# First pair of token blocks: weight low parts by two tiles, a semaphore for the halo, an earlier softmax shift, stores by sequence

**Profile.** The page is one execution under the profiler, slowest core; times in us unless marked ns, Lnnn a source line. Parts: engine busy times, 40 slices in busy tenths (PEclk is TensorE's granted clock), DMA queues, the critical chain, the costliest instruction groups (busy, mean ns, idle before and its releaser), DMA issues.

```text
span 1149.2 us, 33881 instructions
## 1 busy us (share of the span) xinstructions
PE 1129.2 (98%) x13504; PEld 1114.5 (97%) x13504; DVE 786.9 (68%) x1419; ACT 665.2 (58%) x1273; POOL 784.3 (68%) x530
## 2 busy tenths in 40 slices
PE   7899999999999999999999999999999999999997
PEld 5799999999999999999999999999999999999997
DVE  7877766677767677666776767667676676666664
ACT  3555655656656556555655656556566556565554
POOL 5995987678675787757777576786757877576000
PEclk9999999999999999999999999999999999999999
DMA  9013031311303122031311213112031310211100
GB/s 239 10 43 99 28 82 31 97 41 41 81 16 97 41 78 60 22 75 41 97 41 41 70 27 97 41 55 74 22 83 41 89 49 26 63 41 41 43 15 15
DMA packets 57833, 65.97 MB, mean 57 GB/s; under 512 B 8399, under 2 KB 50895, under 8 KB 55883
## 3 DMA queue, kind: packets, MB, share of 16 engines
q1 hardware_dynamic: 57803, 65.55, 21.9%
HBM read 41.14 MB, written 24.38 MB: 57 GB/s over the span
## 4 chain that ended last, share of the span: by engine, by line
PE 95%; POOL 2%; DVE 2%; DMA 0%; ACT 0%; issue 0%; SPq 0%; DVEq 0%; POOLq 0%; ACTq 0%
PE sums L749 47%; PE work L719 15%; PE work L730 14%; PE work L731 9%; PE work L720 8%; PE sums L752 2%; POOL pool_prod L261 1%; POOL pool_acc L263 1%; DVE stage L644 1%; DMA x_first<-x_dram 0%; DVE g_lo L561 0%; POOL pool_acc L254 0%; DVE w_out L626 0%; DVE work L556 0%; ACT g_hi L460 0%
## 5 line engine op out<-in xcount | busy, mean ns | idle before, releaser
L749 PE MATMUL sums<-w_out,g_hi 64*128 64x384 f32 x4096 | 684.8, 351 | 3.7 <-DVE g_lo L561 3.3
L752 PE MATMUL sums<-w_out,g_lo 64*128 64x192 f32 x4096 | 635.8, 247 | 1.2 <-issue 1.2
L749 PEld LDWEIGHTS sums<-w_out,g_hi 64*128 64x128 f32 x4096 | 593.8, 184 | 8.5 <-DVE g_lo L561 4.8
L752 PEld LDWEIGHTS sums<-w_out,g_lo 64*128 64x128 f32 x4096 | 591.7, 187 | 0.0
L556 DVE SCALAR_TENSOR_TENSOR work<-relu,work 128x512 f32<-128x512 f32 x512 | 331.2, 692 | 300.3 <-ACT relu L455 299.5
L455 ACT ACTIVATE relu<-work 128x512 f32<-128x512 f32 x512 | 279.5, 601 | 314.8 <-PE work L731 311.3
L460 ACT CAST g_hi<-work 128x512 fp32r<-128x512 f32 x512 | 300.7, 587 | 82.3 <-DVE work L556 79.6
L561 DVE TENSOR_TENSOR g_lo<-work,g_hi 128x512 fp32r<-128x512 f32 x512 | 330.2, 687 | 14.1
L263 POOL TENSOR_TENSOR pool_acc<-pool_acc,pool_prod 128x768 f32<-128x768 f32 x155 | 288.3, 1860 | 0.0
L261 POOL TENSOR_TENSOR pool_prod<-x_in,w_soft 128x768 f32<-128x768 f32 x150 | 233.7, 1558 | 0.2
L719 PE MATMUL work<-xt_a,w_in 64*128 64x512 f32 x762 | 221.8, 397 | 3.4 <-DVE g_lo L561 2.3
(11 more groups left out here) (61 smaller groups left out, 1001.4 us busy)
## 6 DMA issues: line engine op xcount, KB each, us to landing
x_in<-x_dram SPq DMA_DIRECT2D x60, 336.0 KB, 5.7
turned_dram<-stage SPq DMA_DIRECT2D x30, 384.0 KB, 2.3
out_dram<-x_first SPq DMA_DIRECT2D x120, 96.0 KB, 1.8
stage<-turned_dram SPq DMA_DIRECT2D x120, 64.0 KB, 2.0
stage<-turned_dram SPq DMA_DIRECT2D x120, 32.0 KB, 1.8
w_raw<-weight_gen_dram SPq DMA_DIRECT2D x60, 56.0 KB, 5.9
w_out_raw<-moe_w_out_dram SPq DMA_DIRECT2D x1, 1152.0 KB, 14.4
x_first<-x_dram SPq DMA_DIRECT2D x2, 384.0 KB, 6.0
```

Source lines behind the costliest of these rows:

```text
L749: nc.tensor.matmul(t.sums[n][:, 0:2 * D], t.g_hi[rows, m % G_SLOTS, n * P:(n + 1) * P], t.w_out[rows, j, :], start=(j == 0 and part == 0), ...
L752: ins = nc.tensor.matmul(t.sums[n][:, D:2 * D], t.g_lo[rows, m % G_SLOTS, n * P:(n + 1) * P], t.w_out[rows, j, 0:D], start=False, stop=las ...
```

**Timings so far.**

| | us |
|---|---|
| time, median of 3 (range) | 1151.33 (1150.45 to 1151.61) |
| profiled execution: time, span | 1150.99, 1149.2 |
| TensorE matmul busy | 1129.2 (98%), clock granted 0.999 |
| VectorE busy | 786.9 (68%) |
| ScalarE busy | 665.2 (58%) |
| GpSimd busy | 784.3 (68%) |

**Computes.**

```python
w = softmax(weight_gen, axis=-1)                       # (4, 4096, 8, 7)
x_pad = zeros(6 tokens) ++ x                           # the halo, per sequence
attn[b, s, h, :] = sum_k w[b, s, h, k] * x_pad[b, s + k, h, :]   # 24 features a head
h = attn.reshape(16384, 192) @ w_in                    # w_in 192 x 2048
g = h * clip(h + 3, 0, 6) / 6
out = g @ w_out                                        # w_out 2048 x 192
```

**Modification.** The splits are made in groups of four, then six times two tiles (SPLITS is 7), each piece of w_in one duo ahead of its use and of w_out with it a duo later; TensorE waits for the piece that it needs. The halo's two transfers have a semaphore of their own. The shift of the second softmax runs on GpSimd before tap 5 in place of tap 6, its exp after duo 3 in place of 2, its sum after duo 4 in place of 3. A store is issued per sequence, when that sequence's chunk is staged, over all 128 partitions, and not per token over 32.

```diff
-GROUPS = TILES // EARLY
-TILES_OF = [slice(g * EARLY, (g + 1) * EARLY) for g in range(GROUPS)]
+SPLITS = 1 + (TILES - EARLY) // 2
+TILES_OF = [slice(0, EARLY)] + [slice(2 * d, 2 * d + 2) for d in range(2, 1 + SPLITS)]
...
-SECOND_MAX_AT, SECOND_EXP_AT, SECOND_SUM_AT = 1, 2, 3
+SECOND_MAX_AT, SECOND_EXP_AT, SECOND_SUM_AT = 1, 3, 4
...
-SPLIT_TAP = 6
+SPLIT_TAP, SHIFT_TAP = 6, 5
...
+def w_in_pieces(d):
+    return max(d, 1)
+def w_out_pieces(m):
+    return max(m // 2, 1)
+def splits_after(d):
+    return [g for g in (d + 1,) if g < SPLITS], [g for g in (d,) if 1 <= g < SPLITS]
...
     def store(q, half):
-        sp.wait_ge(s.out_staged, 2 * GT * q + GT * (half + 1))
-        for n in range(GT):
-            start = (half * GT + n) * D + q * PAIR_X
-            sp.dma_start(bass.AP(dram.out.tensor, start, [[TOKENS * D, RUNS], [S * D, B], [1, D]]),
-                         t.out_stage[n * FB:(n + 1) * FB, half, :]).then_inc(s.stored[half], 16)
+        for b in range(B):
+            sp.wait_ge(s.out_staged, 2 * GT * q + GT * half + b + 1)
+            sp.dma_start(bass.AP(dram.out.tensor, b * S * D + half * GT * D + q * PAIR_X,
+                                 [[D, GT], [TOKENS * D, RUNS], [1, D]]),
+                         t.out_stage[:, half, b * D:(b + 1) * D]).then_inc(s.stored[half], 16)
...
     attend(nc.gpsimd, t, t.x_first, t.pool_prod, t.pool_acc, 1, s.pool_step, 0, s.attn_ready,
-           before_tap=lambda: softmax_shift(1))
+           before_tap=lambda: softmax_shift(1), tap=SHIFT_TAP)
...
-    dve.wait_ge(s.x0_loaded, 16 * X0_DMAS)
+    dve.wait_ge(s.halo_loaded, 16 * HALO_DMAS)
     dve.wait_ge(s.halo_zeroed, 1)
     for k in range(K):
+        if k == HALO - GT + 1:
+            dve.wait_ge(s.x0_loaded, 16)
...
-    splits = {0: [(w_in_lo, 1), (w_out_lo, 1)], 1: [(w_in_lo, 2)], 2: [(w_out_lo, 2)],
-              3: [(w_in_lo, 3)], 4: [(w_out_lo, 3)]}
     for d in range(FIRST_DUO + DUOS):
+        if d == TRANSPOSE_DUO:
+            x_lo_first(1, turned_pair(t), turned_b)
+        for_in, for_out = splits_after(d - 1)
+        for group in for_in if d else []:
+            w_in_lo(group)
+        for group in for_out:
+            w_out_lo(group)
         duo(0, d, first=True)
-        for split, group in splits.get(d, []):
-            split(group)
...
# TensorE, in place of the waits for whole groups:
+        if d < HALF_DUOS:
+            pe.wait_ge(s.w_in_lo, w_in_pieces(d))
...
+        if in_first_round(q) and d <= SPLITS + 1:
+            pe.wait_ge(s.w_out_lo, w_out_pieces(2 * d - 2))
```

More of the change, by code:

```diff
@@ L29 @@
 N = P * GT
-X0_DMAS = 3
+HALO_DMAS = 2
 ATTN_STEPS = 2 * K - 2
@@ L39 @@
 EARLY = 4
-GROUPS = TILES // EARLY
-TILES_OF = [slice(g * EARLY, (g + 1) * EARLY) for g in range(GROUPS)]
-COLS_OF = [slice(g * EARLY * P, (g + 1) * EARLY * P) for g in range(GROUPS)]
+SPLITS = 1 + (TILES - EARLY) // 2
+TILES_OF = [slice(0, EARLY)] + [slice(2 * d, 2 * d + 2) for d in range(2, 1 + SPLITS)]
+COLS_OF = [slice(P * tiles.start, P * tiles.stop) for tiles in TILES_OF]
 LOADS = [(TILES_OF[0], COLS_OF[0]), (slice(EARLY, TILES), slice(EARLY * P, FF))]
@@ L247, in w_tap, with attend @@
     return w[:, :, k:k + 1].broadcast_to([P, GT * H, G])
-def attend(eng, t, x, prods, accs, half, step, steps, ready, before_tap=None):
+def w_in_pieces(d):
[4 more added lines that the diff above has]
+    return [g for g in (d + 1,) if g < SPLITS], [g for g in (d,) if 1 <= g < SPLITS]
+def attend(eng, t, x, prods, accs, half, step, steps, ready, before_tap=None, tap=SPLIT_TAP):
     acc = by_head(accs[:, half, :])
@@ L256, in attend @@
     for k in range(2, K):
-        if before_tap is not None and k == SPLIT_TAP:
+        if before_tap is not None and k == tap:
             before_tap()
@@ L282, in sync_program @@
         sp.dma_start(t.x_first[B * r0:B * r1, 0:HALO * D],
-                     in_dram(dram.x, D, (TOKENS * r0 - HALO) * D, HALO * D, r0, r1)).then_inc(s.x0_loaded, 16)
+                     in_dram(dram.x, D, (TOKENS * r0 - HALO) * D, HALO * D, r0, r1)).then_inc(s.halo_loaded, 16)
     sp.dma_start(t.x_first[:, HALO * D:(HALO + GT) * D], in_dram(dram.x, D, 0, GT * D)).then_inc(s.x0_loaded, 16)
@@ L427, in gpsimd_program @@
     pool.wait_ge(s.w_soft_ready, 1)
-    pool.wait_ge(s.x0_loaded, 16 * X0_DMAS)
+    pool.wait_ge(s.halo_loaded, 16 * HALO_DMAS)
+    pool.wait_ge(s.x0_loaded, 16)
     pool.wait_ge(s.x0_rest_loaded, 16)
@@ L494, in duo @@
             return
-        if first and d == TRANSPOSE_DUO:
-            x_hi_first(1, turned_pair(t), turned_b)
         relu(q, 2 * d)
@@ L516, in w_out_hi @@
         nc.scalar.copy(t.w_out[:, TILES_OF[group], 0:D], t.w_out_raw[:, TILES_OF[group], :]).then_inc(s.w_out_hi, 1)
-    splits = {0: [(w_in_hi, 1), (w_out_hi, 1)], 1: [(w_in_hi, 2), (w_out_hi, 2)], 2: [(w_in_hi, 3)],
-              3: [(w_out_hi, 3)]}
     softmax_exp(0)
@@ L525, in scalar_program @@
     for d in range(FIRST_DUO + DUOS):
+        if d == TRANSPOSE_DUO:
+            x_hi_first(1, turned_pair(t), turned_b)
+        for_in, for_out = splits_after(d - 1)
+        for group in for_in if d else []:
+            w_in_hi(group)
+        for group in for_out:
+            w_out_hi(group)
         duo(0, d, first=True)
-        for split, group in splits.get(d, []):
-            split(group)
     with act.Fori(1, PAIRS - 2) as q:
@@ L593, in duo @@
             return
-        if first and d == TRANSPOSE_DUO:
-            x_lo_first(1, turned_pair(t), turned_b)
         gate(q, 2 * d)
@@ L793, in tensor_program @@
     multiply(0, both(1, 0), 1, 1)
-    pe.wait_ge(s.w_in_lo, 2)
+    pe.wait_ge(s.w_in_lo, w_in_pieces(FIRST_DUO))
     bank_free(0, 1)
@@ L835, in __init__ @@
         self.x_loaded = sem("x_loaded")
+        self.halo_loaded = sem("halo_loaded")
         self.x0_loaded = sem("x0_loaded")
```

**After the run.** The edit hardly moved the run time (+0.20%).

| | before | after |
|---|---|---|
| time, median of 18 runs each (us) | 1151.55 | 1153.87 |
| ratio of the runs, 95% interval | | 1.0020 (1.0013 to 1.0026) |
| profiled execution: time, span | 1150.99, 1149.2 | 1153.78, 1152.0 |
| TensorE matmul busy | 1129.2 | 1131.0 |
| VectorE busy | 786.9 | 791.6 |

The kernel became 2.3 us slower, where 5.5 us faster had been forecast. The last two lines of the table divide the 2.8 us between the two profiled executions: 0.75 us were lost by the time the last chunk was staged, and 2.05 us after it, when no compute engine has anything left to do.

What follows compares the result with a forecast made beforehand. TensorE, busy 98% of the span, was taken to bound the kernel. 4.8 us from the opening and 0.7 us from the last store sum to 5.5 us: 1151.3 less 5.5 is about 1145.8 us, range 1143.4 to 1148.6.

Steps and rivals of the forecast that it cites:

- the opening: Before TensorE's last early wait at duo 6: taps, relu wait and moved pieces, less 1.3 us taken back, together 4.8 us.
- the store: At the kernel's end: issuing a store after each of four output chunks overlaps their 1.15 us on VectorE, gaining 0.7 us.
- The taps a microsecond sooner: Opening, VectorE: with the halo signalled alone, the first three taps start once the softmax is done, gaining about 0.9 us.
- The wait for the relu of duo 3: Opening, at 39.4 us: earlier shift and later exp remove nearly all of VectorE's 2.91 us idle time, gaining 2.7 us.
- The finer splits: Opening: one w_in and two w_out pieces move behind duo 5, some 2.5 us; added instructions and tighter meetings take back 1.3.
- The piece of 2.58 us: Opening, VectorE: a w_out piece, half of which, about 1.2 us, priced the pieces moved behind duo 5.
- The rival that the prediction had named: Opening: pieces delay gates of duos 6 and 7, handshakes cause lockstep; net loss 3 us, 1154 us; chance of slower 0.04.

**Why the prediction was wrong.**

Its places were right, its direction was not. It forecast 5.5 us less: 4.8 us from the opening and 0.7 us from the store. Measured were 2.3 us more. The new store is the cause of the slowdown, by 2.4 to 2.5 us. Of the 7.8 us between forecast and measurement some 3 us are the store's, and nearly 5 us are the opening's, which gained nothing on the whole.

**The store (the main cause).** The prediction said that issuing a store after each output chunk would overlap staging and issuing and save 0.7 us. It gave the transfer itself no term, as if that stayed as it was. This is the step that turned the sign. The runs show the opposite sign: the new store alone, on the kernel before, cost 2.5 us (1153.90 us, ratio 1.0019, 1.0009 to 1.0028), and with the old store put back into the changed kernel the time was that of before (1151.47 us, 0.9999). The span ends 6.1 us after the last chunk is staged with the new store, 4.1 us with the old.

The overlap came in part: the first packet leaves 0.4 us after the last chunk is staged, where it had left 0.8 us after it. But the transfer changed. Its outermost dimension in memory went from 32 runs to 4 tokens, and the same 512 packets of 768 B take 4.9 us in place of 2.1 us. The DMA share over the last microseconds went from 0.86 to 0.27, about four engines of sixteen, at 92 GB/s in place of 201. It is not that a packet became slower: by the trace's packet records the median one takes 36 ns in place of 54 ns, and fewer are under way at once. The packet counts fit: 1440 fewer packets under 512 B (8399 to 6959), which is 12 for each of the 120 stores, as if 4 engines closed each store in place of 16. The Trainium skill has the rule ("DMA: Bandwidth & Descriptors", section "Why a DMA increments its semaphore by 16 and not by 1"): a transfer is spread over the largest number of engines up to 16 that divides the slowest dimension of both sides, here 4, and only these engines report its end; the trace agrees, with 4 packets of 4 B beside each store where there had been 16. Only the last stores count: in the other pairs there is time enough, and the last chunk is staged no later with the new store alone (1144.96 us, and 1145.10 us before).

**The taps a microsecond sooner (0.9 us).** This rested on one execution. The wait of 1.0 us for x stands in the profile of before that was read; in two further profiles in which VectorE still waits for all of x (the kernel before with memsets for GpSimd's products, and with the new store) the taps began at 7.85 and 7.90 us with no wait. The early transfers do not land at the same time in every execution, so the term can bring 0.9 us in some and nothing in others.

**The wait for the relu of duo 3 (2.7 us).** An earlier shift and a later exp were to free ScalarE for the relu. The mechanism was right: the wait of 2.91 us is gone. With halo and softmax changes alone, the kernel was 1.85 us faster (0.9986, 0.9976 to 0.9995): real, and less than the 3.6 us that these two terms were to bring.

**The finer splits (2.5 us gained, 1.3 us taken back).** This step failed by its price. The gain was to come from pieces moved behind duo 5, into time in which TensorE has work. The prediction took a piece of two tiles to cost half of one of four, some 1.2 us of w_out. In the trace after, six pieces of w_in take 7.9 us and six of w_out 8.0 us, where three and three had taken 4.4 and 6.5 us: the bill grew by 5.0 us, 0.8 us for each of the six added pieces, where the prediction allowed a tenth of a microsecond for an added instruction and 1.3 us in all. No run shows that tenth. What costs is in large part not size. A low part, a subtraction of two operands in SBUF, is held until the GpSimd instruction under way ends, and then takes 0.4 to 0.6 us; each piece stands in that queue anew. With GpSimd's products and sums replaced by memsets, which read nothing, the pieces took 0.55 to 0.69 us. The Trainium skill says so too ("SBUF — State Buffer", section "Who interferes with whom"): a VectorE instruction with two SBUF inputs contends with a GpSimd instruction that reads SBUF, and the second waits the first out; the trace agrees, since the held pieces end 0.4 to 0.6 us after GpSimd's instruction.

The piece of 2.58 us from which the price was taken was itself held: beside memsets it takes 0.96 us. By the lengths beside memsets, the old six pieces were held an estimated 4.4 us together and the new twelve 8.5 us. In the measured time, finer splits put the kernel back by 1.9 us (1151.47 us with the old store, 1149.55 us without the finer splits). That the holding makes up these 1.9 us is not shown: with the memsets in place, the kernels with finer and with coarse splits end 0.4 us apart (1145.60 and 1145.19 us, intervals of 2 us each way).

The rival that the prediction had named, pieces that delay the gates of duos 6 and 7, came true in part: in the profiled execution the gate of duo 6 starts at 56.30 us, and it had been 55.47 us, although that of duo 5 was 1.6 us sooner than before. That rival's time, 1154 us, is the one measured, but by luck: it had the opening lose 3 us net, and the opening lost nothing; the store did.

**What it did not see: the load of the second softmax's weights.** In the profiled execution after, VectorE comes to the maximum 2.6 us before its data. This is not the cause: with the old store, the maximum a duo later and the shift before tap 6 again, that wait is gone and the kernel takes 1151.34 us (0.9999), the same as with the old store alone (1151.47 us), whose profile has no such wait either.

Taken together, finer splits cost what the rest of the opening gains (1151.47 us for all of it without the store, 1149.55 us without the splits), and the store's 2.4 us are what the time shows.

**What to carry to other kernels.**

Before a transfer is cut another way, count its outermost dimension on both sides: equal bytes in equal rows over about a quarter of the DMA engines took 4.9 us in place of 2.1 us, and it is only the last transfers, with nothing behind them, that show it. The price of an instruction that another engine can hold is not proportional to its size, and each half of a split one is held anew (here an estimated 8.5 us in place of 4.4 us); compare its durations beside an idle and a busy neighbour in the trace before halving one of them in a sum. And look whether a wait that is to be removed stands in more than one execution.

**What the runs showed of the hardware beyond this.**

A VectorE instruction that is held shows no idle time: the same 128x384 subtraction reads as 0.55 us busy or as 1.90 us busy. VectorE's 68% and 69% in the two pages are partly such time. The new store also took SyncE longer to issue, 0.54 us each (median of 120) in place of 0.33 us. In the profiled execution after, TensorE waited 2.26 us up to 30.58 us, and its granted clock was 0.57 from 30 to 31 us and 0.50, that is 1.2 GHz, from 31 to 33 us; the chain of waits runs through VectorE there, so no time is put down to it. In the profile before, a wait of 2.19 us up to 51.85 us left the clock at 1.00.
